# Attention with full 128-row last tiles, and the scores of the two smallest query tiles in one run

## What was changed

The transposes of the query, key, phi and probability tiles and the value matmuls use all 128 rows for the last tile of 64 tokens; the other 64 rows hold zeros (`k_in` is cleared once for this, as the others were). The scores of the query tiles 1 and 0 (units 5 to 8) follow each other directly, tile 0 in the banks of tile 1 from column 256 on; `scored` for units 5 and 6 rises together with that of units 7 and 8, at the end of tile 0.

```diff
--- before.py
+++ after.py
@@ -23,6 +23,7 @@
 UNIT_AT = [sum(UNIT_W[:u]) for u in range(UNITS)]
 UNIT_BANK = [2] + [2, 3] * QTILES
 
+UNIT_OFF = [0, 0, 0, 0, 0, 0, 0, 256, 256]
 UNIT_BANK_FIRST = [2, 0, 1, 6, 7, 2, 3, 0, 1]
 ROW_GROUPS = [(0, 3), (3, 5), (5, 7), (7, 9)]
 T_UNITS = 7
@@ -360,17 +361,20 @@
                       ring[:, at:at + 2 * n].rearrange("p (h q) -> p h q", h=2))]
             if which == 6:
                 c = slice(QTILES * KT_W, HEAD_W)
-                found.append((pT_h[0:ST, :, c], pT_l[0:ST, :, c],
-                              ring[0:ST, at + 2 * n:at + 2 * n + P].rearrange(
+                found.append((pT_h[:, :, c], pT_l[:, :, c],
+                              ring[:, at + 2 * n:at + 2 * n + P].rearrange(
                                   "p (h q) -> p h q", h=2)))
             return found
 
         def unit_bank(m, u):
             return (UNIT_BANK_FIRST if isinstance(m, int) and m == 0 else UNIT_BANK)[u]
 
-        def unit_banks(m, u):
-            at = unit_bank(m, u)
-            return (at, at + 1) if u == 0 else (at,)
+        def unit_at(m, u):
+            return unit_bank(m, u) * BANK + UNIT_OFF[u]
+
+        def meets(m, u, b):
+            at_u, at_b = unit_at(m, u), unit_at(m, b)
+            return at_u < at_b + UNIT_W[b] and at_b < at_u + UNIT_W[u]
 
         def k_place(m):
 
@@ -519,12 +523,10 @@
             def transposes(src, par, dst=tr):
 
                 for t in range(5):
-                    rows = P if t < 4 else ST
-                    tile = src[0:rows, par, t] if par is not None else src[0:rows, t]
+                    tile = src[:, par, t] if par is not None else src[:, t]
                     if par is not None:
                         tile = tile.rearrange("p h d -> p (h d)")
-                    last = nc.tensor.transpose(dst[:, t * P:t * P + rows], tile,
-                                               ident[0:rows, 0:rows])
+                    last = nc.tensor.transpose(dst[:, t * P:(t + 1) * P], tile, ident[:])
                 return last
 
             def tr_q(m, par):
@@ -573,8 +575,8 @@
                 dst = []
                 for h in range(2):
                     u = unit(i, h)
-                    at = unit_bank(m, u) * BANK
-                    before = [b for b in range(u) if unit_bank(m, u) in unit_banks(m, b)]
+                    at = unit_at(m, u)
+                    before = [b for b in range(u) if meets(m, u, b)]
                     if before:
                         pe.wait_ge(maxed, m * UNITS + before[-1] + 1)
                     dst.append(psum[:, at:at + w])
@@ -585,8 +587,8 @@
                         r = slice(h * D, (h + 1) * D)
                         last = nc.tensor.matmul(dst[h], a[r, qs], b[r, 0:w], start=n == 0,
                                                 stop=n == 2, skip_group_check=True)
-                        if n == 2:
-                            last.then_inc(scored, 1)
+                        if n == 2 and i != 1:
+                            last.then_inc(scored, 3 if (i, h) == (0, 1) else 1)
 
             def prob_transposes(m, par, which):
 
@@ -608,10 +610,10 @@
                 else:
                     pe.wait_ge(p_split, START + m * T_UNITS - which)
                 for n, (u, j) in enumerate(blocks):
-                    rows = ST if j == 4 else P
+
                     at = T_BANK[which] * BANK + n * P
-                    src = prob[par][:, UNIT_AT[u] + j * P:UNIT_AT[u] + j * P + rows]
-                    last = nc.tensor.transpose(ring[0:rows, at:at + P], src, ident[:])
+                    src = prob[par][:, UNIT_AT[u] + j * P:UNIT_AT[u] + (j + 1) * P]
+                    last = nc.tensor.transpose(ring[:, at:at + P], src, ident[:])
                 last.then_inc(p_tr, 1)
 
             halves = ((0, 256), (256, S))
@@ -627,7 +629,6 @@
 
             def value_part(m, h, j):
 
-                rows = P if j < 4 else ST
                 needs = {0: 1 + h, 1: 3 + h, 2: 5, 3: 6, 4: 6}[j]
                 pe.wait_ge(p_split, START + m * T_UNITS + needs + 1)
                 if h == 0 and j == 0:
@@ -637,8 +638,8 @@
                     if a >= b:
                         continue
                     at = j * KT_W + (a if j < 4 else 0)
-                    last = three(o_acc[:, a:b], v_h[0:rows, j, h, :], v_l[0:rows, j, h, :],
-                                 pT_h[0:rows, h, at:at + b - a], pT_l[0:rows, h, at:at + b - a],
+                    last = three(o_acc[:, a:b], v_h[:, j, h, :], v_l[:, j, h, :],
+                                 pT_h[:, h, at:at + b - a], pT_l[:, h, at:at + b - a],
                                  False, h == 1 and ((b == 256 and j == 1) or j == 4))
                 if h == 1 and j == 4:
                     last.then_inc(o_done, 1)
@@ -674,9 +675,9 @@
                     tr_k(m + 1, old)
                 prob_transposes(n, old, 5)
                 tile_scores(m, par, 1)
+                tile_scores(m, par, 0)
                 value_part(n, 0, 1)
                 prob_transposes(n, old, 6)
-                tile_scores(m, par, 0)
                 value_part(n, 1, 1)
                 value_part(n, 0, 2)
                 value_part(n, 1, 2)
@@ -921,7 +922,7 @@
 
 
                 dve.wait_ge(scored, m * UNITS + u + 1).then_inc(scores_taken, 1)
-                w, at = UNIT_W[u], unit_bank(m, u) * BANK
+                w, at = UNIT_W[u], unit_at(m, u)
                 causal = mask[:, S0 - w:S0] if u else mask_last[:]
                 nc.vector.tensor_tensor_reduce(
                     out=prob[par][:, UNIT_AT[u]:UNIT_AT[u] + w], in0=psum[:, at:at + w],
@@ -1477,6 +1478,7 @@
         def _(pool):
 
             nc.gpsimd.memset(q_in[:, :, 4], 0.0)
+            nc.gpsimd.memset(k_in[:, :, 4], 0.0)
             nc.gpsimd.memset(v_in[:, :, 4], 0.0)
             nc.gpsimd.memset(m_in[:], 0.0).then_inc(zeroed, 1)
             nc.gpsimd.memset(ident[:], 0.0).then_inc(zeroed, 1)
```

## What the kernel has to compute

```python
scores = scale * np.matmul(q, k.transpose(0, 1, 3, 2))        # [B, H, 576, 576]
scores = np.where(causal, -1000000000.0, scores)
scores = scores - scores.max(-1, keepdims=True)
a = np.exp(scores)
a /= a.sum(-1, keepdims=True) + 1e-09
local = np.matmul(a, v)
q_p = phi(q)                                                   # elu(q) + 1
mem_out = (q_p @ M_prev) / ((q_p @ z_prev)[..., None] + 1e-06)
attn = g * mem_out + (1 - g) * local
x = attn.transpose(0, 2, 1, 3).reshape(B * S, H * D)
x = (silu(x @ w_gate) * (x @ w_val)) @ w_out                   # feed-forward 1
h = x @ w_in
out = (h * sigmoid(1.702 * h)) @ w_out2                        # feed-forward 2
```

## Where the time went without the edit

| | |
|---|---|
| time, median of 3 | 1110.18 us (1109.58 to 1111.14) |
| the profiled execution's own time | 1109.8 us |
| its span in the profile | 1108.0 us |
| busy over the span: TensorE (PE), VectorE (DVE), ScalarE (ACT), GpSimd (POOL) | 1058.4, 588.6, 570.6, 423.0 us |
| busy from 50 to 270 us (220.00 us, within the attention): PE, DVE, ACT, POOL | 214.25, 202.14, 174.30, 144.29 us |
| granted TensorE clock from 50 to 270 us | 1.00 of full speed |

### Profiler output for the unedited kernel

One profiled execution on the slowest core, in us unless ns is written; L12 is line 12 of the kernel. 1 busy time (PEld: TensorE's weight loads), 2 busy tenths in 40 slices (PEclk: granted clock), 3 DMA queues, 4 the chain that ended last, 5 costly groups with the idle time before them and its releaser, 6 DMA issues.

```text
span 1108.0 us, 18865 instructions
## 1 busy us (share of the span) xinstructions
PE 1058.4 (96%) x6136; PEld 973.6 (88%) x6136; DVE 588.6 (53%) x1327; ACT 570.6 (51%) x1280; POOL 423.0 (38%) x417
## 2 busy tenths in 40 slices
PE   4899999998989999999989999989999979999998
PEld 3788888887889999999979999989999968888886
DVE  6799999999777444444652424345432333222221
ACT  4677777787655443443633333366645742323232
POOL 4666665677683350442531401135513640000000
PEclk8999999999999999999989999999999999999999
DMA  6222122220112132123333332134353553444442
GB/s 164 46 56 66 45 55 66 47 53 12 40 57 95 57 110 93 54 96 136 131 124 93 96 90 87 57 109 153 138 181 117 179 166 112 124 126 128 122 128 64
DMA packets 128050, 107.32 MB, mean 97 GB/s; under 512 B 66672, under 2 KB 121968, under 8 KB 127856
## 3 DMA queue, kind: packets, MB, share of 16 engines
q1 hardware_dynamic: 125392, 101.75, 30.5%
q10 hardware_dynamic: 2592, 4.72, 1.3%
HBM read 68.69 MB, written 37.75 MB: 96 GB/s over the span
## 4 chain that ended last, share of the span: by engine, by line
PE 80%; ACT 6%; issue 6%; DVE 4%; POOL 2%; DMA 2%; SPq 1%; DVEq 0%; ACTq 0%; POOLq 0%
PE psum L551 25%; PE psum L553 24%; PE psum L552 24%; ACT prob L1218 3%; PE psum L586 2%; PE psum L526 2%; PE psum L614 2%; ACT pT_h L1194 1%; DMA hs<-hid 1%; DVE prob L926 1%; ACT qlast_h L1180 0%; POOL wop L1560 0%; DVE xop L1016 0%; DMA wst<-in_moe_w_in_dram 0%; DVE pT_l L917 0%
## 5 line engine op out<-in xcount | busy, mean ns | idle before, releaser
L551 PE MATMUL psum<-xop,wop 128*128 128x384 f32 x840 | 282.4, 336 | 10.6 <-DVE g_ring L1051 5.1
L553 PE MATMUL psum<-xop,wop 128*128 128x384 f32 x840 | 281.6, 335 | 0.0
L552 PE MATMUL psum<-xop,wop 128*128 128x384 f32 x840 | 281.6, 335 | 0.0
L1022 DVE TENSOR_TENSOR hh<-hs,hh 128x384 fp32r<-128x384 f32 x168 | 114.0, 689 | 212.1 <-ACT hh L1330 211.7
L1330 ACT CAST hh<-hs 128x384 fp32r<-128x384 f32 x168 | 86.0, 513 | 224.4 <-PE psum L553 210.1
L551 PEld LDWEIGHTS psum<-xop,wop 128*128 128x128 f32 x840 | 158.5, 189 | 12.6 <-issue 8.6
L552 PEld LDWEIGHTS psum<-xop,wop 128*128 128x128 f32 x840 | 158.6, 189 | 0.0
L553 PEld LDWEIGHTS psum<-xop,wop 128*128 128x128 f32 x840 | 158.4, 189 | 0.0
L1560 POOL TENSOR_TENSOR wop<-wst,wop 128x512 fp32r<-128x512 f32 x60 | 82.8, 1400 | 99.7 <-ACT wop L1230 99.7
L551 PE MATMUL psum<-wo,hh 128*128 128x512 f32 x288 | 113.1, 393 | 5.5 <-DVE hh L1022 5.5
L552 PE MATMUL psum<-wo,hh 128*128 128x512 f32 x288 | 112.6, 391 | 0.0
(11 more groups left out here) (153 smaller groups left out, 2023.6 us busy)
## 6 DMA issues: line engine op xcount, KB each, us to landing
hid<-v_ring SPq DMA_DIRECT2D x168, 192.0 KB, 1.9
hs<-hid SPq DMA_DIRECT2D x168, 192.0 KB, 2.3
wst<-in_moe_w_in_dram SPq DMA_DIRECT2D x10, 512.0 KB, 4.7
out_dram<-yo ACTq DMA_DIRECT2D x18, 256.0 KB, 3.1
q_in<-in_q_dram SPq DMA_DIRECT2D x32, 128.0 KB, 2.3
k_in<-in_k_dram SPq DMA_DIRECT2D x32, 128.0 KB, 2.5
v_in<-in_v_dram SPq DMA_DIRECT2D x32, 128.0 KB, 2.2
wo_raw<-in_moe_w_out_dram SPq DMA_DIRECT2D x16, 256.0 KB, 3.3
```

What stands on the lines that cost most here:

```text
L551: nc.tensor.matmul(dst, ah, bh, start=start, stop=False, skip_group_check=True)
L552: nc.tensor.matmul(dst, ah, bl, start=False, stop=False, skip_group_check=True)
L553: return nc.tensor.matmul(dst, al, bh, start=False, stop=stop, skip_group_check=True)
L1022: nc.vector.tensor_tensor(hh[:, slot, 1], hs[:, slot], hh[:, slot, 0], ALU.subtract).then_inc(hh_lo, 1)
```

## On the chip

Run time went down by 1.0%.

The changed kernel takes 1099.48 us (median of 4 runs, 1097.0 to 1100.01) against 1109.88 us for the kernel before in the same session: ratio 0.9897, 95% interval 0.9879 to 0.9914. It is 10.4 us faster, three times the 3.3 us forecast, and outside the range.

What follows compares the result with a forecast made beforehand. In attention, TensorE and VectorE were taken as nearly full, with VectorE's waits deciding the gain: 0.55 us removed against 0.33 us added, net -0.22 us a pair, over 15 pairs -3.3 us, giving 1107.0 us, between 1101.0 and 1112.5.

Steps and rivals of the forecast that it cites:

- TensorE's saving: Attention, per pair of heads: gaps ahead of 64-row groups and a wait go, freeing some 0.9 us on TensorE.
- a wait of 0.40 us for a maximum: TensorE, ahead of the smallest tile's scores: this wait goes, as they now need only what the scores before them needed.
- The waits that go: VectorE in the attention: an earlier TensorE should remove waits of 0.19, 0.15 and some 0.2 us, together 0.55 us.
- three places: VectorE's 0.19 us wait on ScalarE behind TensorE's transposes, and two smaller gaps of some 0.2 us together, should go.
- The fourth wait: VectorE's 0.15 us wait on ScalarE, behind TensorE's transposes, was to go with an earlier TensorE.
- the price of the later signal: VectorE's maximum of the second tile, told after the smallest tile's three passes at 0.11 us: costs 0.33 us a pair.
- The route to a slower kernel: Attention: VectorE's small waits stay and later scores cost 0.33 us in 15 pairs, 1115 us; slower by over 0.2%: 0.22.

## Review

### Why the prediction was right in direction and three times too small

The main cause: VectorE, not TensorE, set the length of a pair of heads, and the change took away the places where VectorE waited for TensorE's results. A pair went from 16.43 to 15.77 us. Of the 10.24 us by which the attention ends earlier in the profiled executions, twelve such pairs make 7.8 us; its end saves another 3.8 us and its start loses 1.3 us. The prediction named this mechanism, and counted 15 pairs; the sizes of its terms were off.

- **That TensorE's saving would not all be paid out was right, but the saving itself was larger than forecast.** The forecast was 0.9 us a pair freed on TensorE, a wait of 0.40 us for a maximum among it, with the rest turning into new waits. A pair became 0.66 us shorter, and TensorE's weight load waits longer at two places: 0.68 us for 0.36 us ahead of the scores that now run together, and 0.38 us ahead of the value matmuls. The sum, 1.36 us, is what was freed. That it is VectorE that caps the gain was shown by the halves: with the full 128-row tiles alone the kernel took 1098.87 us, with the scores of the two smallest tiles in one run (the joint run) alone 1101.95 us (the kernel before 1110.42 us in that session), and with both 1099.48 us (1109.88 us). Either half removes most of VectorE's waits, so together they bring no more than the first alone. A change of VectorE's program alone also moves the pair: with the steps of one row sum moved back, the kernel before took 16.22 us a pair for 16.43.

- **The waits that go were mis-sized.** The prediction took three places, 0.19 us and two of 0.1 us, at their idle time: 0.40 us. They returned 0.65 us (0.28, 0.21 and 0.16 us from start to start). In these rows an instruction of VectorE that is ready mostly starts about 0.08 us before its predecessor ends (151.07 + 0.75 = 151.82, and the next starts at 151.74); one that waits loses this overlap besides the idle time that the row shows.

- **The fourth wait returned nothing.** The 0.15 us ahead of the first row-sum addition, the start of a group's row scaling, did vanish from the trace, but the addition then lasted 0.14 us longer (0.75 us for 0.61), as it ended with GpSimd's multiplication in either kernel. With a reciprocal in place of the additions, which leaves out the normalisation of the probabilities, and with the full 128-row tiles alone, that step took 0.18 us for 0.70 and the pair 0.35 us less. The Trainium skill says in "SBUF — State Buffer", section "Who interferes with whom", that VectorE and GpSimd share a pair of ports, which one takes for a whole instruction, and that `tensor_scalar` can be an operation that needs it; the ends 0.02 us apart, in both kernels, agree with it.

- **The step that failed is the price of the later signal.** The prediction charged 0.33 us a pair for telling unit 5's scores only when the smallest tile is done. That charge is 0.33 of the 0.44 us a pair by which the forecast fell short. VectorE's wait there did grow, by 0.29 us. But the row-sum step just behind needs an exponential of ScalarE that was late by as much (in the kernel before the step starts 0.03 us after the end of unit 4's exponential): unit 6's maximum came 0.77 us after unit 5's before, and 0.48 us after it with the change. The sum over both is zero. With the joint run alone the same two figures were 0.28 us more and 0.30 us less. With the reciprocal in the step, and the full 128-row tiles in both kernels, unit 6's maximum came 0.76 us after unit 5's without the joint run and 0.47 us with it. Without the joint run the reciprocal, which GpSimd did not hold, still started 0.03 us after the exponential ended, so it is the exponential that holds this step, not GpSimd.

So of the forecast -0.55 + 0.33 = -0.22 us a pair the first term, the waits, measured -0.66 and the second, the signal, 0.00. In the first term two errors partly cancel: three waits returned 0.25 us more than their idle time, the fourth 0.15 us less. The route to a slower kernel, that the small waits stay and the later signal costs its price, fell on both counts.

Ahead of the last tile's 64-row instructions TensorE was idle for 0.17 us in the kernel before. With rows and zeros filling the tile this gap is gone at the key and phi transposes and at the value matmuls; behind the query transposes 0.23 us of idle time stands in its place. "TensorEngine Tiling (Array Packing)" of the Trainium skill, section "Key Properties", says that a change of the tiling mode drains the engine; the gaps that went agree with it, but no run here shows that such a drain is what they were.

What stays open is the one wait that VectorE has left, 0.60 us a pair for unit 5's scores. The joint run shares a bank of PSUM between tiles 1 and 0, so their scores are told together. Telling unit 5 earlier in the same banks would let TensorE write a bank that VectorE reads; it was not tried, and no run shows what it would cost or bring.

### What to carry to other kernels

When two engines are both over 90% busy, follow the one with the least slack from one instruction to the same instruction of the next turn, in both directions of the change: subtract starts from starts, since idle time leaves out the lost overlap, and a wait inside an instruction shows up as its duration. A delay ahead of an instruction that is itself held by another engine is free, up to the length of that hold; so look at what the next instructions wait for before charging it. Savings on an engine that doesn't set the period don't add up: once its partner's waits are gone, the second saving buys nothing.

### What the runs showed of the hardware

An addition on 2 elements a partition took 0.17 us in the kernel before while GpSimd was idle (from 143.96 to 144.64 us):

```profile
144.43 0.17 DVE L937 TENSOR_SCALAR rowsum<-rowsum 128x2 f32<-128x2 f32 x1
```

On 2 or 3 elements it took up to 0.75 us in the rows shown when GpSimd was in the midst of an instruction, and it ended about when that one did; a reciprocal of the same shape stayed at 0.16 to 0.18 us beside GpSimd. With the reciprocal in place of the addition the changed kernel's pair went from 15.77 to 15.34 us, and its time from 0.9897 to 0.9807 of that of the kernel before (1088.79 us). That kernel leaves out the normalisation of the probabilities, so it prices what the additions lose beside GpSimd, nearly as much as the change itself gained, and is no way to get it.
